# A linear recurrence with two FFN layers: who makes the copies of the scaled r and k at levels 4, 5 and 6

### What does this kernel compute?

```python
# r, k, v, w: (4 batches, 8 heads, 768 tokens, 48), float32
for t in range(S):
    cur = np.einsum('bhd,bhe->bhde', u[None] * kt, vt)
    y[:, :, t] = np.einsum('bhd,bhde->bhe', rt, state + cur)
    state = wt[:, :, :, None] * state + np.einsum('bhd,bhe->bhde', kt, vt)
x = y as (3072 tokens, 384)
h = x @ w_in            # 384 -> 2048
x = np.where(h > 0.0, h, exp(min(h, 0)) - 1.0) @ w_out   # first layer
h = x @ w_in2
out = (h / (1.0 + exp(-h))) @ w_out2                     # second layer
```

### What was edited?

From batch-tile 5 on (`bt > BATCH`), ScalarE writes the copies of levels 4, 5 and 6, in a new step `keep` at the end of its slots 2 and 3, after `g_hi`. It waits on `dt_chain` for the product of the level before. VectorE waits on the new semaphore `operands_kept` where its own copy was. The first 5 batch-tiles keep the copy on VectorE. The places and sizes are the same: 112 partitions by 512 values.

```diff
+        def level_operands(buffer, lv):
+            h = 1 << lv
+            whole = buffer[0:ROWS, 0]
+            return bass.AP(whole.tensor, whole.offset + h,
+                           [[whole.ap[0][0], ROWS], [PAIRS * C - h, 2], [2 * h, PAIRS * C // (2 * h)], [1, h]])
+        def kept_operands(par, lv):
+            return e_rk[0:ROWS, par, 6 - lv].rearrange("p x q (m h) -> p x (q m) h", h=1 << lv)
...
@@ VectorE, scale()
                 if lv >= 4:
                     if lv == 4 and isinstance(bt, int) and 2 <= bt < BATCH + 2:
                         dve.wait_ge(S["levels_done"], 2 * (bt - 1))
-                    nc.vector.tensor_copy(e_rk[0:ROWS, par, 6 - lv].rearrange("p x q (m h) -> p x (q m) h", h=h), rk)
+                    if isinstance(bt, int) and bt <= BATCH:
+                        nc.vector.tensor_copy(kept_operands(par, lv), rk)
+                    else:
+                        dve.wait_ge(S["operands_kept"], 3 * (bt - BATCH - 1) + lv - 3)
...
@@ ScalarE
+            def keep(i, b, s):
+                bt = BATCH * i + b + 1
+                par = (b + 1) % 2
+                if exists(bt, BATCH * TILES):
+                    for _, lv in DOUBLINGS[s]:
+                        if lv >= 4:
+                            act.wait_ge(S["dt_chain"], 2 * DOUBLE * bt + 2 * lv)
+                            nc.scalar.copy(kept_operands(par, lv),
+                                           level_operands(rkw[:, par], lv)).then_inc(S["operands_kept"], 1)
...
@@ ScalarE, ffn()
                     if f < FC - 2 or not end:
                         high_g(*follow[1:])
+                    for t, b, s in carried_slots(layer, i, f):
+                        keep(i + t, b, s)
...
@@ ScalarE, ahead of the layers
             slot(1, 0, 2)
+            keep(1, 0, 2)
             high_g(0, 1)
             slot(1, 0, 3)
+            keep(1, 0, 3)
```

More of the change, by code:

```diff
@@ L136, in build @@
             "zeroed", "pool_chain", "prod_ready", "prod_own", "nat_scaled", "red_done", "dt_chain",
-            "levels_done", "ktok_ready", "a_ready", "kv_ready", "s_updated", "y_done", "yt_ready",
+            "levels_done", "operands_kept", "ktok_ready", "a_ready", "kv_ready", "s_updated", "y_done", "yt_ready",
             "w_hi_ready", "w_lo_ready", "x_hi_ready", "x_lo_ready", "h_ready", "t_ready", "e_ready", "g_ready",
@@ L490, in scale @@
                     dve.wait_ge(S["dt_chain"], done)
-                whole = buffer[0:ROWS, 0]
-                rk = bass.AP(whole.tensor, whole.offset + h,
-                             [[whole.ap[0][0], ROWS], [PAIRS * C - h, 2], [2 * h, n], [1, h]])
+                rk = level_operands(buffer, lv)
                 if lv >= 4:
```

### What did one profiled run look like?

The page is one execution under the profiler, slowest core; times in us unless marked ns, Lnnn a source line. Parts: engine busy times, 40 slices in busy tenths (PEclk is TensorE's granted clock), DMA queues, the critical chain, the costliest instruction groups (busy, mean ns, idle before and its releaser), DMA issues.

```text
span 1203.6 us, 19367 instructions
## 1 busy us (share of the span) xinstructions
PE 991.8 (82%) x6976; PEld 815.1 (68%) x6976; DVE 671.0 (56%) x942; ACT 459.5 (38%) x1037; POOL 639.9 (53%) x422
## 2 busy tenths in 40 slices
PE   0264668677878787878787999999999999999998
PEld 0253556556767566657675888888788888888887
DVE  7999687878787878796978642121211212121211
ACT  2133343343434333344334555454432333233322
POOL 7855688685756566666667323356633333333332
PEclk9998798888989888889898999999999999999999
DMA  8232441332314231414140402113210101010000
GB/s 245 68 68 59 109 123 45 112 72 72 77 37 111 61 85 37 111 35 114 37 111 7 102 11 86 49 40 105 66 53 1 53 0 52 0 52 0 24 3 27
DMA packets 62763, 75.88 MB, mean 63 GB/s; under 512 B 31072, under 2 KB 42720, under 8 KB 61280
## 3 DMA queue, kind: packets, MB, share of 16 engines
q1 hardware_dynamic: 49744, 63.33, 19.8%
q10 hardware_dynamic: 12944, 11.50, 3.4%
HBM read 59.07 MB, written 15.73 MB: 62 GB/s over the span
## 4 chain that ended last, share of the span: by engine, by line
PE 60%; DVE 24%; issue 9%; POOL 3%; DMA 1%; ACT 1%; DVEq 0%; POOLq 0%; ACTq 0%; SPq 0%
DVE rkw L500 10%; PE acc_ps L859 10%; PE acc_ps L861 9%; PE acc_ps L863 9%; PE h_ps L841 9%; PE h_ps L842 9%; PE h_ps L843 9%; DVE totals L488 6%; PE a_ps L788 3%; DVE coef L447 2%; DVE state L511 2%; PE y_ps L820 2%; DVE e_rk L498 1%; DVE g L554 1%; PE a_ps L781 1%
## 5 line engine op out<-in xcount | busy, mean ns | idle before, releaser
L396 POOL TENSOR_TENSOR g_lo<-g,g_hi 128x512 fp32r<-128x512 f32 x192 | 258.0, 1344 | 508.6 <-ACT g_hi L712 508.5
L859 PE MATMUL acc_ps<-g_hi,wout_hi 128*128 128x512 f32 x576 | 243.6, 423 | 0.1
L712 ACT CAST g_hi<-g 128x512 fp32r<-128x512 f32 x192 | 119.2, 621 | 312.2 <-PE acc_ps L863 219.2
L841 PE MATMUL h_ps<-x_hi,win_hi 128*128 128x512 f32 x576 | 228.4, 397 | 11.9 <-DVE x_lo L545 8.4
L861 PE MATMUL acc_ps<-g_lo,wout_hi 128*128 128x512 f32 x576 | 234.0, 406 | 0.0
L863 PE MATMUL acc_ps<-g_hi,wout_lo 128*128 128x512 f32 x576 | 233.5, 405 | 0.0
L557 DVE TENSOR_TENSOR g<-h_ps,g 128x512 f32<-128x512 f32 x96 | 66.3, 691 | 289.2 <-ACT g L703 289.2
L842 PE MATMUL h_ps<-x_lo,win_hi 128*128 128x512 f32 x576 | 225.8, 392 | 0.0
L843 PE MATMUL h_ps<-x_hi,win_lo 128*128 128x512 f32 x576 | 225.1, 391 | 0.0
L500 DVE TENSOR_TENSOR rkw<-rkw,totals 112x512 f32<-112x512 f32 x138 | 179.5, 1301 | 0.0
L781 PE MATMUL a_ps<-ident,rkw 112*128 112x112 f32 x92 | 21.9, 328 | 182.7 <-DVE rkw L500 177.5
(11 more groups left out here) (80 smaller groups left out, 1268.1 us busy)
## 6 DMA issues: line engine op xcount, KB each, us to landing
rkw<-dt_dram SPq DMA_DIRECT2D x46, 288.0 KB, 5.1
nat<-nat_dram SPq DMA_DIRECT2D x10, 1152.0 KB, 5.1
stage<-wt_dram SPq DMA_DIRECT2D x20, 384.0 KB, 3.3
v_sb<-v_dram SPq DMA_DIRECT2D x24, 288.0 KB, 5.5
stage<-wt_dram ACTq DMA_DIRECT2D x12, 384.0 KB, 3.1
x_dram<-yt ACTq DMA_DIRECT2D x48, 96.0 KB, 1.8
z_dram<-ys SPq DMA_DIRECT2D x6, 768.0 KB, 3.9
xn<-z_dram SPq DMA_DIRECT2D x6, 768.0 KB, 5.2
```

Source lines behind the costliest of these rows:

```text
L396: nc.gpsimd.tensor_tensor(g_lo[:, f % 2], g[:, f % 2], g_hi[:, f % 2].bitcast(F32), ALU.subtract).then_inc(S["g_lo_ready"], 1)
L712: nc.scalar.copy(g_hi[:, f % 2], g[:, f % 2]).then_inc(S["g_hi_ready"], 1)
L841: nc.tensor.matmul(h_ps[f % 2][:], win_hi[:, p, c, cols], x_hi[:, c], start=(c == 0), stop=False)
L859: nc.tensor.matmul(acc_ps[m][:], wout_hi[:, f // 2, f % 2, cols], g_hi[:, f % 2], start=(f == 0), stop=False)
```

### How long did it take before?

| | before |
|---|---|
| median time | 1206.83 us |
| profiled execution: span | 1203.6 us |
| TensorE matmul busy | 991.8 us (82%) |
| VectorE busy | 671.0 us (56%) |
| ScalarE busy | 459.5 us (38%) |
| GpSimd busy | 639.9 us (53%) |
| chain that ended last | PE 60%, DVE 24%, issue 9%, POOL 3% |
| of it at DVE `rkw` L500, `totals` L488, `e_rk` L498 | 10%, 6%, 1% |

### Faster or slower?

The edit saved 2.8% of the run time.

The changed kernel takes 1175.16 us (median of four runs, 1170.26 to 1175.84) against 1207.57 us for the kernel before, run beside it: a ratio of 0.9715, 95% interval 0.9689 to 0.9740.

What follows compares the result with a forecast made beforehand. VectorE's string of small steps was taken to set the pace beside the first FFN layer. Per batch 0.4 won, 0.2 won and 0.3 lost make 0.3 us, times 19 about 6 us gained: 1201 us, range 1190 to 1212.

Steps and rivals of the forecast that it cites:

- VectorE's string of steps: Beside the first FFN layer, about 60 to 700 us: VectorE's small steps set the pace; TensorE waits 108.5 us.
- The step that failed: VectorE copies, 57 of 72: delay behind GpSimd mostly falls on the next product, so each copy counts about 0.4 us.
- The level 5 and 6 terms: Copies of levels 5 and 6 in batches 5 to 23: 0.2 us won and 0.3 us lost per batch.
- level 4: Level 4 copy in batches 5 to 23: 0.4 us won per batch, ready in time where VectorE is late.
- The level 6 term: Level 6 copy overlaps only the totals step: roughly level if that takes 0.95 us, otherwise 0.3 us lost; 0.3 lost counted.
- The handover: Between VectorE and ScalarE: about 0.62 us for ScalarE's copy, plus perhaps 0.1 us each way.
- ScalarE's place in line: Levels 5 and 6 start behind down products and g_hi: 0.5 us later per batch, about 1216 us; slower-end chance 0.22.

### Why was the prediction wrong?

The forecast was 1201 us, from 1190 to 1212; measured were 1175.16 us. The direction was right: VectorE's string of steps sets TensorE's pace while the recurrence rides along, and TensorE's wait for its products there fell from 108.5 to 77.2 us.

**The main cause.** VectorE and GpSimd take turns: a VectorE copy or two-input product that comes while a GpSimd instruction is under way ends only after it, and a copy that gets in first leaves the product behind it to wait. Moving 57 copies to ScalarE, which isn't held up by GpSimd (618 ns a copy), took many of these waits away: VectorE's busy time fell by 54.8 us, 0.96 us for a copy that takes 0.41 to 0.43 us alone. The runs show that GpSimd's work makes the gain. Copies that stay on VectorE but in a form that isn't held up, though longer (0.68 us each), made the kernel 20 us faster (1187.88 us); with GpSimd's products and rescalings in its slots cut to one column each, the same edit made it 21 us slower (1061.87 against 1040.64 us). And with that cut the change itself made the kernel 52 us slower (1092.52 us).

**The step that failed: "I expect much of that delay to fall on the next VectorE product instead. So I count about 0.4 us a copy."** Only a part is passed on. Leaving the 57 copies out altogether, on every engine, took 68 us off, 1.2 us each; making each of them twice cost 30 us of time and 39 us of VectorE's busy time, 0.69 us each. GpSimd often has another instruction ready when the first ends, and VectorE's next one then waits for that. The trace of the kernel before showed this and I read only one row of it: the level 5 copy ended at 312.19 us, the product at 313.86, the last totals step (112x4) at 314.74 and the level 6 product at 316.47, each behind another GpSimd instruction (ends 311.91, 313.32, 314.72, 315.92). Most copies were short there, as I had said (47 of 57 took 0.41 to 0.43 us), but that was not their price: 44 of the 57 products right behind a copy took 1.09 us or more, against 0.68 us alone. What is passed on went to another place than forecast: the products became shorter by 43 us, and the last totals step longer by 23 us.

**The level 5 and 6 terms.** I had forecast a gain of 0.4 us a batch at level 4, 0.2 at level 5 and a loss of 0.3 at level 6. With ScalarE making the copies of one level only, the kernel gained 7.9, 19.2 and 10.7 us over 19 batches: 0.4, 1.0 and 0.6 us a batch. That level 4 came out right is in part luck: I had put its copy as ready in time, and VectorE stood still 12.1 us for it. The level 6 term doesn't follow from its own rows. Beside a totals step of 0.95 us, a copy of 0.62 us with 0.1 us of handover each way is hidden, and by these rows some 0.3 to 0.4 us of VectorE's copy is won, not "roughly level"; and 10 of the 19 last totals steps were that long or longer (9 took 0.15 us). With level 6 alone that step took 737 ns on average, and VectorE stood still for the copies for only 6.4 us in all.

**The handover was too small as well.** I had taken about 17 us in all for it from the 23 us of the copies. The change takes 35 us more than the kernel without the copies (1175.16 against 1140.39 us). The handovers of 0.1 us each way, for which I had no row, are not it: in the slot read after the change about 0.03 us passed each way. It is ScalarE's place in line, which I had named as the way to a slower end: the copy stands behind the down product and `g_hi`. With the copies of levels 4 and 5 put ahead of `g_hi`, the kernel took 1137.30 us, about as little as without any copies (what this gain is made of is partly open, see below). So that rival was at work, and it was outweighed. With GpSimd's slot work cut it decided the sign: of the 52 us lost there, 41 came back when these copies went ahead of `g_hi` (1051.26 us).

**The other rivals.** The TensorE clock doesn't explain 32 us. The mean granted clock was 0.936 before and 0.937 after, and of the changed kernel one execution at 0.955 took 1175.28 us and one at 0.937 took 1170.26 us. The mean hides stages (0.84 before and 0.92 after between 165 and 270 us, but 0.89 and 0.71 between 60 and 165 us), yet TensorE's matmuls became only 6.9 us shorter in all (991.8 to 984.9 us). Nor is it the number or plain length of VectorE's instructions: as said, copies that stayed there and were longer gained 20 us.

**What stays open.** Why moving ScalarE's copies ahead of `g_hi` gained 38 us, while VectorE's wait for them shrank by only 12 us (28.7 to 16.8 us), isn't separated: VectorE's busy time fell by another 23 us in that kernel, 14 of them in the last totals step. And how many waits a copy causes isn't fixed: one left out gave 1.2 us, one added cost 0.53 us of the kernel's time.

### What carries over to other kernels?

Where VectorE sets the pace and GpSimd works on SBUF beside it, count VectorE's copies and two-input products by the waits that they and the instruction behind them meet, not by their length: lay the two engines' rows side by side, and look where their ends pair up. Here a copy of 0.41 us was worth 1.2 us when it went. Move it to ScalarE, or give it a form with one input that isn't held up (a sum over an axis of length 1 for a copy, a product over pairs for pairwise products), and put the helper's step in its queue ahead of whatever waits for TensorE. ScalarE's copies of levels 4 and 5 put ahead of `g_hi`, with the totals steps as products over pairs, took this kernel to 1110.89 us, ratio 0.9183 (0.9166 to 0.9199).

### What did the runs show of the hardware?

- A 112x4 two-input product took 150 ns at the least, 1717 ns on average after the change, and up to 3.47 us behind one GpSimd product of 4.04 us; as a reduction of the same values it took 149 ns on average, 155 at the most.
- No reduction read here was held up by GpSimd: 57 copies in that form took 671 to 687 ns each, with GpSimd busy beside many of them. The "VectorE: DVE Perf Modes" page of the Trainium skill ("Rules for kernel authors") calls `tensor_reduce` the slowest VectorE operation and advises to consider another structure where it is on a hot path. It is the slower one alone, as 679 against 426 ns show, and the runs with GpSimd's slot work cut agree (21 us slower); beside GpSimd's work the measurement decides otherwise, 20 us faster.
- GpSimd itself gained little from the copies that left: `g_lo` took 1344 ns on average before and 1335 ns after, and GpSimd's busy time fell from 639.9 to 634.4 us.
